# One loop body for both unit sizes on every engine but TensorE in a forgetting-attention and two-MoE kernel

**Profiler page.** One profiled execution on the slowest core, in us unless ns is written; L12 is line 12 of the kernel. 1 busy time (PEld: TensorE's weight loads), 2 busy tenths in 40 slices (PEclk: granted clock), 3 DMA queues, 4 the chain that ended last, 5 costly groups with the idle time before them and its releaser, 6 DMA issues.

```text
span 664.4 us, 15670 instructions
## 1 busy us (share of the span) xinstructions
PE 623.4 (94%) x4965; PEld 585.3 (88%) x4966; DVE 433.3 (65%) x959; ACT 311.7 (47%) x522; POOL 171.2 (26%) x204
## 2 busy tenths in 40 slices
PE   7999999999459999999999999994899999999996
PEld 6788888888359999999999999994899999999996
DVE  6887998998548484655565675744465556447742
ACT  3677677766223444343434444431553535436640
POOL 8312225334610023314131405053111010111111
PEclk9999999999669999999999999997899999999999
DMA  9999967751337072735252544611476455465610
GB/s 154 135 206 185 212 127 158 149 109 57 121 101 260 3 273 66 249 109 203 88 204 84 220 158 144 225 36 66 148 265 225 140 195 167 140 236 179 206 36 25
DMA packets 144186, 100.69 MB, mean 152 GB/s; under 512 B 106287, under 2 KB 135066, under 8 KB 144144
## 3 DMA queue, kind: packets, MB, share of 16 engines
q1 hardware_dynamic: 136976, 87.42, 49.0%
q0 software_dynamic: 7168, 12.73, 5.3%
HBM read 79.46 MB, written 30.08 MB: 165 GB/s over the span
## 4 chain that ended last, share of the span: by engine, by line
PE 80%; DVE 8%; issue 6%; POOL 4%; DMA 1%; ACT 1%; SPq 1%; POOLq 0%; DVEq 0%
PE bank_a L1042 8%; PE bank_a L1043 7%; PE bank_a L1044 7%; PE banks_y L1053 4%; PE banks_y L1051 4%; PE banks_y L1052 4%; PE bank_b L1042 3%; PE bank_b L1044 2%; PE bank_b L1043 2%; PE bank_b L828 2%; PE banks_y L898 2%; PE banks_y L906 2%; PE banks_s L1064 2%; PE banks_s L885 2%; PE bank_b L1051 2%
## 5 line engine op out<-in xcount | busy, mean ns | idle before, releaser
L1492 DVE TENSOR_TENSOR w_lo<-raw_w,w_hi 128x768 fp32r<-128x768 f32 x128 | 115.1, 952 | 33.3 <-ACT w_hi L1184 33.2
L1184 ACT ACTIVATE w_hi<-raw_w 128x768 fp32r<-128x768 f32 x128 | 99.1, 835 | 10.0 <-issue 10.0
L1042 PE MATMUL bank_a<-x_hi,w_hi 128*128 128x384 f32 (+2 forms) x288 | 97.7, 339 | 1.2 <-DVE x_lo L1850 0.7
L1043 PE MATMUL bank_a<-x_lo,w_hi 128*128 128x384 f32 (+2 forms) x288 | 95.5, 332 | 0.0
L1044 PE MATMUL bank_a<-x_hi,w_lo 128*128 128x384 f32 (+2 forms) x288 | 95.5, 331 | 0.0
L719 POOL DMA_INDIRECT sorted_rows<-row_send,slot_idx x32 | 34.0, 1061 | 202.7 <-DVE slot_idx L1839 195.3
L729 POOL DMA_INDIRECT out<-row_send,out_idx x24 | 23.9, 997 | 170.9 <-DVE row_send L1906 155.5
L1042 PEld LDWEIGHTS bank_a<-x_hi,w_hi 128*128 128x128 f32 x288 | 54.4, 189 | 5.9 <-issue 4.1
L1390 ACT ACTIVATE h_hi<-bank_a 128x384 fp32r<-128x384 f32 (+1 forms) x48 | 21.6, 450 | 73.0 <-PE bank_a L1044 73.0
L1043 PEld LDWEIGHTS bank_a<-x_lo,w_hi 128*128 128x128 f32 x288 | 54.4, 189 | 0.6
L1044 PEld LDWEIGHTS bank_a<-x_hi,w_lo 128*128 128x128 f32 x288 | 54.3, 188 | 0.7
(11 more groups left out here) (290 smaller groups left out, 1517.8 us busy)
## 6 DMA issues: line engine op xcount, KB each, us to landing
raw_w<-in_moe_w SPq DMA_DIRECT2D x30, 1536.0 KB
sorted_rows<-pad_row SPq DMA_DIRECT2D x8, 582.0 KB
raw_f<-in_f_logit SPq DMA_DIRECT2D x32, 144.0 KB
raw_k<-in_k SPq DMA_DIRECT2D x32, 144.0 KB, 3.7
raw_q<-in_q SPq DMA_DIRECT2D x32, 144.0 KB, 4.0
raw_v<-in_v SPq DMA_DIRECT2D x32, 144.0 KB, 3.5
xs<-sorted_rows SPq DMA_DIRECT2D x11, 388.0 KB, 4.4
xs<-sorted_rows SPq DMA_DIRECT2D x16, 194.0 KB, 3.2
```

The lines of the kernel that those rows point to most:

```text
L1042: pe.matmul(bank, hi, x_hi[:, kd, 0:size], start=(kd == 0), stop=False)
L1043: pe.matmul(bank, hi, x_lo[:, kd, 0:size], start=False, stop=False)
L1184: act.activation(w_hi[:, sl, :], raw_w[:, sl, :], ACT.Copy).then_inc(w_split_hi, 1)
L1492: dve.tensor_tensor(w_lo[:, sl, :], raw_w[:, sl, :], w_hi[:, sl, :].bitcast(F32), ALU.subtract).then_inc(w_split_lo, 1)
```

**Starting point.**

- median of 3 runs: 666.64 us (664.34 to 666.84)
- span of the profiled execution (its own time): 664.4 us
- TensorE busy: 623.4 us, 94%
- VectorE busy: 433.3 us, 65%
- ScalarE busy: 311.7 us, 47%
- GpSimd busy: 171.2 us, 26%

**Computes.**

```python
def _attn_ref(q, k, v, f_logit) -> np.ndarray:
    B, H, S, D = q.shape
    f = 1.0 / (1.0 + np.exp(-f_logit))
    state = np.zeros((B, H, D, D), dtype=np.float32)
    y = np.zeros_like(q)
    for t in range(S):
        state = f[:, :, t, :, None] * state + np.einsum('bhd,bhe->bhde', k[:, :, t], v[:, :, t])
        y[:, :, t] = np.einsum('bhd,bhde->bhe', q[:, :, t], state)
    return y.astype(np.float32)

def _moe_ref(x, expert_emb, tau, w1, w2) -> np.ndarray:
    N, D = x.shape
    E = expert_emb.shape[0]
    xn = x / (np.linalg.norm(x, axis=-1, keepdims=True) + 1e-06)
    en = expert_emb / (np.linalg.norm(expert_emb, axis=-1, keepdims=True) + 1e-06)
    logits = xn @ en.T / tau
    expert_idx = np.argmax(logits, axis=1)
    logits_shift = logits - logits.max(-1, keepdims=True)
    probs = np.exp(logits_shift)
    probs /= probs.sum(-1, keepdims=True) + 1e-09
    gate_w = probs[np.arange(N), expert_idx]
    out = np.zeros((N, D), dtype=np.float32)
    for e in range(E):
        mask = expert_idx == e
        if not mask.any():
            continue
        h = np.maximum(x[mask] @ w1[e], 0.0)
        out[mask] = gate_w[mask, None] * (h @ w2[e])
    return out.astype(np.float32)

def _moe2_ref(x, w_skip, w_gate, w1, w2) -> np.ndarray:
    N, D = x.shape
    E = w_gate.shape[1]
    skip_score = x @ w_skip
    do_compute = skip_score > 0
    out = x.copy()
    if not do_compute.any():
        return out.astype(np.float32)
    xc = x[do_compute]
    logits = xc @ w_gate
    e_idx = np.argmax(logits, axis=1)
    logits_s = logits - logits.max(-1, keepdims=True)
    probs = np.exp(logits_s)
    probs /= probs.sum(-1, keepdims=True) + 1e-09
    gate_w = probs[np.arange(len(xc)), e_idx]
    y = np.zeros_like(xc)
    for e in range(E):
        mask = e_idx == e
        if not mask.any():
            continue
        h = np.maximum(xc[mask] @ w1[e], 0.0)
        y[mask] = gate_w[mask, None] * (h @ w2[e])
    out[do_compute] = xc + y
    return out.astype(np.float32)

def reference(**kwargs):
    moe_kwargs = {k[4:]: kwargs[k] for k in kwargs if k.startswith('moe_')}
    moe2_kwargs = {k[5:]: kwargs[k] for k in kwargs if k.startswith('moe2_')}
    attn_kwargs = {k: kwargs[k] for k in kwargs if not k.startswith(('moe_', 'moe2_'))}
    attn_out = _attn_ref(**attn_kwargs)
    B, H, S, D = attn_out.shape
    x = np.ascontiguousarray(attn_out.transpose(0, 2, 1, 3)).reshape(B * S, H * D)
    x = _moe_ref(x=x, **moe_kwargs)
    return _moe2_ref(x=x, **moe2_kwargs)
```

**Modification.** All engines but TensorE get one body per layer, which always handles the largest unit (448 rows in the first layer, 384 in the second); only TensorE keeps a body for each size, and in the second layer only for its first half: the contraction has one body whose third slot is conditional. The first unit of an expert is unrolled on the other engines, later ones lie in a loop. The smaller unit of an expert now comes last. The plan is packed differently, with sizes in grains of 32 rows. The loops over experts begin on an instruction fetch block. Rows are loaded in two or three transfers that are always issued together, padding grows by one block of 128 rows, and two more pieces of PSUM are cleared at the start, before TensorE's warm-up. The sizes of the units stay.

```diff
 HB = 64
+GRAIN_BITS = 5
+GRAIN = 2 ** GRAIN_BITS
+QUOTIENT_BITS = 12
 BIG = float(2 ** 20)
 SAFE_DECAY = 1e-15
 HUGE = 1e18
 TINY = 1e-30
-PACK_BITS = 5
+PACK_BITS = 12
+UNITS_AT, LARGES_AT, FIELD = 8, 4, 15
 PACK = 2 ** PACK_BITS
...
-    REG = N + 3 * P
+    REG = N + 4 * P
     ROW = DM + 4
     GATE, TOKEN = DM, DM + 1
     WELEM = KD * F
     SLOTS = 3
     MIXED_SLOTS = 4
     SMALL, LARGE = 3 * P, 3 * P + HB
-    SIZES = ((SMALL, LARGE), (2 * P, 3 * P))
+    SIZES = ((3 * P, LARGE), (2 * P, 3 * P))
+    PAD_BLOCKS = (4, 3)
+    ROWS = SIZES[1][-1]
...
-        def over_experts(engine, m, unit, before_units=None):
-
-
-            small_size, large_size = SIZES[m]
-            if before_units is None:
-                engine.wait_ge(plan_ready[m], 1)
-            with engine.Fori(0, E if before_units is None else E + 1) as e:
-                entry = e + 1 if before_units is None else e
-                both = engine.value_load(plan[m][0:1, 2, bass.ds(entry, 1)], min_val=0, max_val=PACK * (N // large_size + E + 1))
-                sizes = both & (PACK - 1)
-                u0 = both >> PACK_BITS
-                small = sizes & 1
-                larges = in_range(sizes >> 1, 0, N // large_size)
-                with engine.If(small > 0):
-                    unit(e, u0, small_size, 0, small, larges)
+        def packed_plan(engine, m, entry):
+
+            both = engine.value_load(plan[m][0:1, 2, bass.ds(entry, 1)], min_val=0, max_val=PACK * (N // SIZES[m][-1] + E + 1))
+            return both, both >> PACK_BITS, (both >> UNITS_AT) & FIELD, (both >> LARGES_AT) & FIELD
+
+        def over_experts(engine, m, first_unit, later_unit):
+
+
+            most = N // SIZES[m][-1]
+            engine.wait_ge(plan_ready[m], 1)
+            engine.addr_align(bass.FETCH_BLOCK_INSTRUCTIONS, max_nops=0)
+            with engine.Fori(0, E) as e:
+                both, u0, units, larges = packed_plan(engine, m, e + 1)
+                units = in_range(units, 1, most + 1)
+                first_unit(e, u0, units)
+                settle(engine)
+                with engine.If(units > 1):
+                    with engine.Fori(1, units) as j:
+                        later_unit(e, u0 + j, j, units)
+                        settle(engine)
                     settle(engine)
-                with engine.If(larges > 0):
-                    with engine.Fori(0, larges) as j:
-                        unit(e, u0 + small + j, large_size, j, small, larges)
+                settle(engine)
+
+        def sized_units(engine, m, sized, rest, before_units):
+
+
+            *sizes, large_size = SIZES[m]
+            most = N // large_size
+            engine.addr_align(bass.FETCH_BLOCK_INSTRUCTIONS, max_nops=0)
+            with engine.Fori(0, E + 1) as e:
+                both, u0, units, larges = packed_plan(engine, m, e)
+                with engine.If(units > 0):
+                    with engine.Fori(0, in_range(units, 1, most + 1)) as j:
+                        for i, size in enumerate(sizes):
+                            settle(engine)
+                            with engine.If(((both >> i) & 1) + j > larges):
+                                sized(e, u0 + j, size)
+                                settle(engine)
                         settle(engine)
-                if before_units is not None:
+                        with engine.If(larges > j):
+                            sized(e, u0 + j, large_size)
+                            settle(engine)
+                        rest(e, u0 + j, (both & 1) + j, larges)
+                        settle(engine)
                     settle(engine)
-                    with engine.If(e < 1):
-                        before_units()
-                        settle(engine)
                 settle(engine)
-
-        def in_first(engine, m, size, j, small, body):
-
-            if size == SIZES[m][0]:
+                with engine.If(e < 1):
+                    before_units()
+                    settle(engine)
+                settle(engine)
+
+        def if_last(engine, units, body):
+
+            settle(engine)
+            with engine.If(units < 2):
                 body()
-            else:
                 settle(engine)
-                with engine.If(j + small < 1):
-                    body()
-                    settle(engine)
-
-        def in_last(engine, m, size, j, larges, body):
-
-            settle(engine)
-            if size == SIZES[m][0]:
-                with engine.If(larges < 1):
-                    body()
-                    settle(engine)
-            else:
-                with engine.If(larges - j < 2):
-                    body()
-                    settle(engine)
-
-        def slices_at_once(size):
-            return 1 if size == SIZES[1][0] else 2
+
+        def at_end(e):
+
+            return (e + 1) >> (E.bit_length() - 1)
...
-                def pad(e, m=m, blocks=3 - m):
+                def pad(e, m=m, blocks=PAD_BLOCKS[m]):
...
-                    sp.dma_start(xs[:], rows_at(0, 3)).then_inc(f["xs_first"], 16)
-
-                    def load_mixed(size, first_row):
-                        if size == SMALL:
-                            sp.dma_start(xs[:, 0:2, :], rows_at(first_row, 2)).then_inc(f["xs_first"], 16)
-                            sp.dma_start(xs[:, 2:3, :], rows_at(first_row + 2 * P, 1)).then_inc(f["xs_second"], 16)
-                        else:
-                            sp.dma_start(xs[:], rows_at(first_row, 3)).then_inc(f["xs_first"], 16)
-                            sp.dma_start(xs_more[0:HB, :], sorted_rows[0][bass.ds(first_row + SMALL, HB), :]).then_inc(f["xs_second"], 16)
-
-                    def mixed(e, u, size, j, small, larges):
+
+                    def load_mixed(first_row):
+                        sp.dma_start(xs[:, 0:2, :], rows_at(first_row, 2)).then_inc(f["xs_first"], 16)
+                        sp.dma_start(xs[:, 2:3, :], rows_at(first_row + 2 * P, 1)).then_inc(f["xs_second"], 16)
+                        sp.dma_start(xs_more[0:HB, :], sorted_rows[0][bass.ds(first_row + SMALL, HB), :]).then_inc(f["xs_second"], 16)
+
+                    load_mixed(0)
+
+                    def rows_free(u):
+                        sp.wait_ge(f["turned"], MIXED_SLOTS * u + turned_at_start)
                         settle(sp)
-                        with sp.If(u > 0):
-                            if size == SMALL:
-                                sp.wait_ge(pads_in[0], 16 * (e + 1))
-                                settle(sp)
-                            else:
-                                with sp.If(j + small < 1):
-                                    sp.wait_ge(pads_in[0], 16 * (e + 1))
-                                    settle(sp)
-                            sp.wait_ge(f["turned"], MIXED_SLOTS * u + turned_at_start)
+                        sp.wait_ge(f["kept"], u + 1)
+                        settle(sp)
+
+                    def first_mixed(e, u, units):
+                        settle(sp)
+                        with sp.If(e > 0):
+                            sp.wait_ge(pads_in[0], 16 * (e + 1))
                             settle(sp)
-                            sp.wait_ge(f["kept"], u + 1)
-                            settle(sp)
-                            load_mixed(size, e * REG + j * LARGE + small * (0 if size == SMALL else SMALL))
-                            settle(sp)
-                        with sp.If(u < 1):
-                            if size == SMALL:
-                                sp.sem_inc(f["xs_second"], 16)
-                            else:
-                                sp.dma_start(xs_more[0:HB, :], sorted_rows[0][SMALL:SMALL + HB, :]).then_inc(f["xs_second"], 16)
-                            settle(sp)
-
-                        def second_weights():
+                            rows_free(u)
+                            load_mixed(e * REG)
                             wait_split(sp, e, 2)
                             settle(sp)
                             load_w2(0, e)
-
-                        def weights_of_expert():
-                            with sp.If(e > 0):
-                                second_weights()
-                            sp.wait_ge(f["turned"], MIXED_SLOTS * u + MIXED_SLOTS + turned_at_start)
                             settle(sp)
-                            with sp.If(e < E - 1):
-                                pad(within(e + 1, 1, E - 1))
+                        sp.wait_ge(f["turned"], MIXED_SLOTS * u + MIXED_SLOTS + turned_at_start)
+                        settle(sp)
+                        with sp.If(e < E - 1):
+                            pad(within(e + 1, 1, E - 1))
                             wait_split(sp, e + 1, 1)
                             settle(sp)
-                            with sp.If(e < E - 1):
-                                load_w1(0, within(e + 1, 1, E - 1))
-                            with sp.If(e > E - 2):
```

(257 more changed lines are left out.)

48 lines of the change are left out of this document (28 added, 20 removed).

**Outcome.** The kernel now needs 3.6% more time.

The changed kernel takes 689.67 us (687.76 to 691.23) beside 666.2 us: the ratio is 1.0361, with a 95% interval of 1.0337 to 1.0385. The span of the profiled execution went from 664.4 to 685.9 us.

The account below looks back on a forecast made before the run. The prediction took TensorE to bound the expert loops. Its terms, -1.0 +0.2 +0.2 +0.1 +1.3 +0.9, gave +1.7 us, half of it doubtful; it took +0.9, from 666.6 to 667.5 us, range 664.0 to 671.5.

Parts of the forecast that it names:

- The sixteen units, one per expert: Loops over experts: 288 matmuls of one kind are sixteen units, nearly surely one per expert; unit sizes and matmuls stay.
- rest last: Order of units within an expert: with nearly surely one unit per expert, placing the smaller last reorders nothing.
- The start of the second layer's work: Second layer's start: TensorE waits 2.59 us for the queue engine's second signal; the new kernel gains some 1.0 us.
- row loads that are issued back to back: Second layer's start: both loads issued together, two slots turned while the third travels; some 1.0 us gained.
- the price of control at a unit border: TensorE's unit borders: 0.11 us of control each, 24 more such places, 2.6 us at most; 1.3 taken.
- units of 256 columns: VectorE now handles 384 columns, 1.45 us per block where TensorE needs 1.05: 0.3 us per unit, 0.9 in all.
- the earlier memsets: Before the warm-up: two more memsets delay TensorE's first transposes by perhaps 0.2 us.
- The strongest way to the other side: Shorter code, aligned loops remove queue-engine stalls and more of the second layer's 4.2 us start: 662 us; faster 0.14.

**Why the prediction was wrong.**

**What was right.** The sixteen units, one per expert, and their matmuls are unchanged; the order "rest last" moved nothing. The start of the second layer's work was correctly seen as only a small gain: from the last first-layer unit's start to the first second-layer matmul it takes 56.60 us instead of 57.17. The 1.0 us expected of row loads that are issued back to back is there (3.3 us instead of 4.2 from their issue to TensorE's first transpose), and part of the gain is lost again: 2.44 us instead of 0.07 pass between TensorE's last warm-up matmul and the first of the unit, with 3.3 us of control there instead of 2.8.

**The step that failed: the price of control at a unit border.** The prediction took the visible gap at a border of the kernel before, 0.11 us beyond a matmul's 0.18, for what the border's control costs. It priced 24 further places with control at 0.11 us each, 2.6 us at most, and took 1.3. The gap was only what stuck out. The raw records of TensorE's sequencer show 3.22 us of control at that border, hidden under 2.98 us of matmuls issued ahead. The cover was used up: at 13 of the 14 borders between units of one layer the control was at most 0.3 us shorter than those matmuls, or longer, so nearly all of what is added shows. The change took that border from 20 instructions and 3.22 us to 27 and 4.15 us, others from 2.8 to 4.2 and from 3.4 to 4.6, and the time from a unit's last matmul start to the next unit's first, over the 14 borders, rose from 4.1 to 20.8 us. This is the main cause of the slowdown: 16.7 of the 21.5 us between the profiled executions, 12.2 of them at the thirteen borders that have only the longer control. It is shown from both sides: with TensorE's loop alone put back to two full bodies, the changed kernel took 675.57 us instead of 689.67 (ratio to before 1.0164 instead of 1.0361; the long branch told of below went with it), and with eight more counter increments at each border and nothing else changed, the kernel before took 680.67 us, 15.4 more than its 665.25 in the same comparison. There the gaps at the 14 borders rose by 12.7 us for 1.1 us of control each.

**What it did not see: one long branch, and the order of the bodies in memory.** At the end of the first unit a branch that jumps over the body for large units took 3.47 us, while the instruction queue moved a block of 16 KB; 4.66 us passed between two starts of matmuls, and then TensorE ran at 0.50 of its clock for 5.6 us. With that body placed first in memory, so that the small unit's end runs on, the long branch, the long gap and the half clock behind it were gone and the kernel took 682.02 us instead of 689.67. So the order of the two bodies decides it here. That the branch waited for code is not shown outright: the trace does not name the engine whose code was moved, and with the bodies swapped a block moved near this place without the long branch. The Trainium skill, page "Runtime: NRT & Kernel Launch", section "Instruction fetch mechanics", says that a taken branch whose target is not in the loaded window forces a transfer before execution goes on; this case's 3.47 us branch, with one transfer of 16 KB inside it and another 0.7 us behind its end, fits that. The kernel before had two long branches (4.2 and 5.5 us) in the pass without units, up to 2.3 us after the plan was written, and none at a later border of the layer; the changed kernel had two there (3.3 and 4.2 us), which ended as the plan was ready, and the third at that border. Which block was missing in the changed kernel was not established: an outer If around two bodies did not bring the long branch, and taking the loops' alignment away changed neither it (3.36 us) nor the time (689.93 us).

**A term about right in the changed kernel: units of 256 columns.** VectorE and ScalarE handling 384 columns there was priced at 0.3 us per unit, 0.9 in all. In the changed kernel these three units were 1.2 us longer inside. With TensorE's loop put back they were 2.6 us longer, and a wait for h_lo, the low part of the hidden values that VectorE makes, of 0.3 us appeared. The part of ScalarE and of VectorE in this was not separated.

**The rest.** With TensorE's loop put back, 1.6 of the 3.6% remain, some 10 us. In the profiled execution of that kernel, its fastest, 6.6 us remain. The largest parts are 2.6 us inside the 256-column units, 1.2 at borders of the second layer, and 3.0 from a later start of the first layer. Of these last, 2.2 us were already there ahead of the plan, in an execution with a stretch of half clock near its start; the other 0.8 come after that, where three long branches took 11.9 us in all instead of two that took 9.7. Why its other executions are 1 to 4 us longer is open. The effect of the earlier memsets and of the larger padding was not measured by itself.

**The strongest way to the other side** was that shorter code and aligned loops would remove stalls. On the queue engine something of this may show: from the plan's last step to the first row load of the second layer it took 2.8 us instead of 3.5. TensorE's control, the one on the path, became longer.

**What to carry to other kernels.**

A gap that is nearly zero does not say that what it hides is nearly free: look in the sequencer's records for how long the control takes and how early it starts, and take the difference as the slack. Here 17 matmuls of lead, 3 us, were used up, and 1.1 us of added control at each of 14 borders, 15.5 us in all, came back as 12.7 us of longer gaps and 15.4 us of time. The order of conditional bodies in memory is worth a trial of its own: one swap took away a branch of 3.47 us between two units, and the half clock behind it. That a first pass which touches all blocks of code, while the engine waits for data anyway, would do the same was not tested.

**What the runs showed of the hardware.**

- TensorE's sequencer ran about 17 matmuls with their weight loads ahead, 2.9 to 3.0 us at 384 columns and 3.4 to 3.5 us at 448. The Trainium skill, page "Advanced Engine Details and Errata", section "Engine Queue Depths", gives 64 for TensorE, with the remark that tiling complicates it; the lead that this trace shows is about 34 instructions.
- On that sequencer a compare-and-branch took mostly 67 to 85 ns when not taken and 204 to 234 ns when taken, a register load from SBUF at a border 0.30 us, a counter increment 51 ns but 0.15 us to the next instruction. The Trainium skill, page "Advanced Engine Details and Errata", section "Control Flow Timing", states about 108 ns for a compare-and-branch; the trace shows both less and about twice that.
- Three to five branches of TensorE in each profiled execution took 1.9 to 6.4 us, and a 16 KB transfer of the instruction queue overlapped each; 3.36 and 3.47 us were those in the middle of the first layer. After the 4.3 us of idle TensorE there in the changed kernel, the granted clock was 0.50 until 5.6 us into the next unit, the lower of the two levels (1.2 of 2.4 GHz); at its thirteen other borders, with 0.4 to 1.7 us from start to start, it stayed at 1.00.
